# First chunk's attention: turned probabilities in a PSUM bank of their own, copied by ScalarE, and inputs fetched in another order

**Profile.** How to read it: one execution, slowest core, us unless ns; L and a number is a source line. 1 busy time by engine, 2 the same in 40 slices (tenths; PEclk the granted TensorE clock), 3 DMA queues, 4 the chain that set the end, 5 groups by cost and what they waited for, 6 DMA issues and landing times.

```text
span 839.1 us, 13702 instructions
## 1 busy us (share of the span) xinstructions
PE 791.8 (94%) x4674; PEld 677.9 (81%) x4675; DVE 518.0 (62%) x1093; ACT 416.0 (50%) x991; POOL 303.0 (36%) x235
## 2 busy tenths in 40 slices
PE   3789999999999999999999999939999999999995
PEld 3578888888888888888898899837888888888883
DVE  4856665567555765576557334366676767767752
ACT  5578876656765676567666554523113223123000
POOL 4358743324332433343323221624325053253100
PEclk9999999999999999999999999959999999999998
DMA  9851111112110211021101200419363635634110
GB/s 321 278 172 41 36 36 36 35 35 74 35 35 24 83 38 36 18 73 36 36 17 40 101 0 1 139 63 334 130 206 102 230 113 189 223 113 163 51 38 25
DMA packets 33460, 78.78 MB, mean 94 GB/s; under 512 B 3744, under 2 KB 4544, under 8 KB 33408
## 3 DMA queue, kind: packets, MB, share of 16 engines
q1 hardware_dynamic: 18064, 36.38, 13.6%
q10 hardware_dynamic: 12224, 31.46, 10.8%
q0 software_dynamic: 3120, 10.26, 3.1%
HBM read 65.71 MB, written 12.37 MB: 93 GB/s over the span
## 4 chain that ended last, share of the span: by engine, by line
PE 88%; ACT 4%; DVE 3%; issue 2%; DMA 1%; POOL 1%; SPq 0%; DVEq 0%; POOLq 0%; ACTq 0%
PE acc L403 23%; PE ps_h L388 23%; PE ps_h L513 14%; PE acc L532 14%; PE ps_s L354 3%; PE acc L521 2%; PE misc L372 2%; PE ps_s L365 2%; PE misc L421 2%; PE misc L502 1%; ACT ps_s L620 1%; PE misc L414 1%; ACT ps_h L620 1%; DMA mask_sb<-in_masks 1%; ACT u_sb L635 1%
## 5 line engine op out<-in xcount | busy, mean ns | idle before, releaser
L1045 POOL TENSOR_TENSOR g_lo<-u_sb,g_hi 128x384 fp32r<-128x384 f32 x96 | 97.0, 1010 | 293.9 <-DVE g_hi L784 293.7
L388 PE MATMUL ps_h<-xT_hi,w_hi 128*128 128x384 f32 x384 | 133.9, 349 | 1.3 <-DVE xT_lo L767 1.3
L388 PE MATMUL ps_h<-xT_lo,w_hi 128*128 128x384 f32 x384 | 130.2, 339 | 0.0
L388 PE MATMUL ps_h<-xT_hi,w_lo 128*128 128x384 f32 x384 | 130.1, 339 | 0.0
L631 ACT ACTIVATE u_sb<-u_sb 128x384 f32<-128x384 f32 x96 | 50.3, 524 | 155.4 <-DVE u_sb L773 155.4
L403 PE MATMUL acc<-w_hi,g_hi 128*128 128x512 f32 x288 | 119.7, 416 | 2.0 <-ACT rows L646 1.1
L403 PE MATMUL acc<-w_lo,g_hi 128*128 128x512 f32 x288 | 113.1, 393 | 0.0
L403 PE MATMUL acc<-w_hi,g_lo 128*128 128x512 f32 x288 | 112.8, 392 | 0.0
L773 DVE TENSOR_SCALAR u_sb<-ps_h 128x384 f32<-128x384 f32 x96 | 53.5, 557 | 93.3 <-PE ps_h L388 93.3
L1083 POOL TENSOR_TENSOR w_lo<-stage,w_hi 128x1024 f32 (+1 forms) x32 | 75.7, 2395 | 34.7 <-ACT w_hi L581 25.0
L581 ACT ACTIVATE w_hi<-stage 128x1024 f32 (+1 forms) x32 | 31.6, 1048 | 109.0 <-issue 91.1
(11 more groups left out here) (166 smaller groups left out, 1638.5 us busy)
## 6 DMA issues: line engine op xcount, KB each, us to landing
stage<-in_w ACTq DMA_DIRECT2D x32, 512.0 KB, 4.9
stage<-in_pack SPq DMA_DIRECT2D x44, 352.0 KB, 2.9
stage_w<-in_w ACTq DMA_DIRECT2D x28, 512.0 KB, 4.1
x_row<-dispatched_x SPq DMA_DIRECT2D x22, 258.0 KB
w_loaded<-in_w_in SPq DMA_DIRECT2D x8, 512.0 KB, 7.5
w_loaded<-in_w_out SPq DMA_DIRECT2D x8, 512.0 KB, 5.0
dispatched_x<-x2T SPq DMA_DIRECT2D x8, 258.0 KB, 5.4
stage_w<-in_w SPq DMA_DIRECT2D x4, 512.0 KB, 6.6
```

Source lines behind the costliest of these rows:

```text
L388: mm = pe.matmul(ps_h[f % 2][:, 0:CHUNK], w[:, o:o + P], x[:, c % 2, k, :], start=(k == 0 and w is w_hi and x is xT_hi), stop=(k == KD - 1 ...
L1045: nc.gpsimd.tensor_tensor(g_lo[:, n % RING, :], u_sb[:, n % RING, :], g_hi[:, n % RING, :].bitcast(F32), ALU.subtract).then_inc(g_lo_done, 1)
```

**Old kernel.**

| what | us |
|---|---|
| median of three runs | 842.98 |
| span of the profiled execution | 839.1 |
| TensorE busy in the span | 791.8 (94%) |
| first scores product starts | 7.14 |
| scores products of every second group on the chain of waits start | 13.50, 21.11, 28.73, 36.34 |
| last mask pair of the stage ahead of gemm1 (group 8) starts | 41.58 |
| first `gemm1` product starts | 43.97 |

**Task.**

```python
# attention, q, k, v: [4, 8, 576, 64]
scores = scale * np.matmul(q, k.transpose(0, 1, 3, 2))
rel = pos[:, None] - pos[None, :]
mask_plain = (rel >= 0) & (rel < 32)                            # heads 0 to 3
mask_dil = (rel >= 0) & (rel < 32 * 4) & (rel % 4 == 0)         # heads 4 to 7
scores = np.where(masks, scores, -1e9); scores -= max
attn = exp(scores); attn = attn / (sum(attn) + 1e-9)
x = attn @ v                                                    # to [2304, 512]
# MLP
h = x @ w_in                                                    # [2304, 2048]
g = h * tanh(softplus(h))
x = g @ w_out                                                   # [2304, 512]
# eight experts, top-1
e_idx = argmax(x @ w_gate); gate_w = softmax(x @ w_gate)[e_idx]
eom = sigmoid(x @ w_output_gate)
out[mask] = gate_w * eom * (relu(x[mask] @ w1[e]) @ w2[e])      # for each expert e
```

**Modification.** The turned probabilities of the first eight groups go to the bank `acc[2]`, in place of the free columns of the scores' banks. ScalarE copies them, after the exponentials of the next group and ahead of `split_qk`; VectorE's `mask_scores` waits for `probsT_full` instead of following its own copy. The three masks come by three transfers, group 1 by ScalarE's queue, and VectorE's first subtraction no longer stands behind the masks. The three early weight pieces are fetched two groups later and split by ScalarE and GpSimd at groups 3 to 5 instead of 0 to 2.

```diff
--- before.py
+++ after.py
@@ -152,8 +152,10 @@
         ps_s = ctx.enter_context(nc.psum_tensor("ps_s", [P, 2, 512], F32))
         misc = ctx.enter_context(nc.psum_tensor("misc", [P, 512], F32))
         acc = [ctx.enter_context(nc.psum_tensor(f"acc{i}", [P, 512], F32)) for i in range(3)]
-
-        first_in = sem("first_in")
+        turned = acc[2]
+
+        mask_in = [sem(f"mask_in{i}") for i in range(KINDS)]
+        ident_in = sem("ident_in")
         consts_in = sem("consts_in")
         half_set = sem("half_set")
         zeroed = sem("zeroed")
@@ -280,15 +282,23 @@
                     sp.dma_start(to.rearrange("p (k d) -> p k d", k=2),
                                  w_out_v[:, 2 * (n - SET):2 * (n - SET) + 2, :]).then_inc(w_raw[i], 16)
 
+            def load_mask(m):
+                sp.dma_start(mask_sb[:, m, :], masks[m]).then_inc(mask_in[m], 16)
+
             load_group(0)
-            sp.dma_start(ident[:, :], eye).then_inc(first_in, 16)
-            sp.dma_start(mask_sb[:, :, :], masks.rearrange("m q k -> q m k")).then_inc(first_in, 16)
-            for G in range(1, NG):
+            load_mask(FIRST)
+            load_group(2)
+            load_mask(INNER)
+            sp.dma_start(ident[:, :], eye).then_inc(ident_in, 16)
+            load_group(3)
+            load_w(0)
+            load_group(4)
+            load_w(1)
+            for G in range(5, NG):
                 load_group(G)
-                if G <= W_EARLY:
-                    load_w(G - 1)
-            for i in range(W_EARLY, NG - 1):
+            for i in range(2, NG - 1):
                 load_w(i)
+            load_mask(STRADDLE)
             sp.dma_start(tri_sb[:, :, :], tri.rearrange("m q k -> q m k")).then_inc(consts_in, 16)
             sp.dma_start(smalls[:, :], small).then_inc(consts_in, 16)
             sp.dma_start(gate_sb[:, :, :], gates.rearrange("(k p) e -> p k e", p=P)).then_inc(consts_in, 16)
@@ -362,7 +372,8 @@
                     pe.wait_ge(probsT_copied, G)
                 for h in range(HG):
                     at = T_OFF + h % 2 * QP
-                    mm = pe.transpose(ps_s[:, h // 2, at:at + QP], probs_place(G)[:, h, :], ident[0:QP, 0:QP])
+                    to = turned[:, h * QP:(h + 1) * QP] if G < NG else ps_s[:, h // 2, at:at + QP]
+                    mm = pe.transpose(to, probs_place(G)[:, h, :], ident[0:QP, 0:QP])
                 mm.then_inc(probsT_full, 1)
 
             def values(G, bank):
@@ -467,7 +478,7 @@
 
             scores(0)
             scores(1)
-            pe.wait_ge(first_in, 16 * 2)
+            pe.wait_ge(ident_in, 16)
             for G in range(NG + 1):
                 if G > 0:
                     if G > 2:
@@ -624,6 +635,13 @@
                 if G > 1:
                     act.wait_ge(rsum_done, G - 1)
                 nc.scalar.activation(sums_eps[:, r, :], sums[:, r, :], ACT.Copy, bias=1e-9).then_inc(eps_done, 1)
+
+            def copy_turned(G):
+
+                act.wait_ge(probsT_full, G + 1)
+                if G > 0:
+                    act.wait_ge(values_done, G)
+                nc.scalar.activation(probsT[:, :], turned[:, 0:HG * QP], ACT.Copy).then_inc(probsT_copied, 1)
 
             def gate_q(n):
                 u = u_sb[:, n % RING, :]
@@ -677,16 +695,19 @@
                     if c > 0 and st == LOGITS_AT + 1:
                         soft(c - 1)
 
+            act.dma_start(qkv[:, 1, 0:PACK], pack[P:2 * P, :]).then_inc(qkv_in[1], 16)
             nc.scalar.preload_act_table_set("natural_log_exp_and_others")
             act.wait_ge(half_set, 1)
             split_qk(0)
             split_qk(1)
             for G in range(NG + 1):
                 probs_of(G)
+                if G > 0:
+                    copy_turned(G - 1)
                 if G + 2 <= NG + 1:
                     split_qk(G + 2)
-                if G < W_EARLY:
-                    split_mlp(G)
+                if 3 <= G < 3 + W_EARLY:
+                    split_mlp(G - 3)
             for c in range(last):
                 round_(c)
             act.wait_ge(values_done, GROUPS)
@@ -729,6 +750,8 @@
             def mask_scores(G):
                 dve.wait_ge(scores_ready, G + 1)
                 m = mask_of(G)
+                if 2 <= G <= NG:
+                    dve.wait_ge(probsT_full, G - 1)
                 nc.vector.scalar_tensor_tensor(out=probs_place(G).rearrange("q (o j) k -> q o (j k)", o=2),
                                                in0=ps_s[0:QP, :, 0:T_OFF], scalar=SCALE,
                                                in1=mask_sb[:, m:m + 1, :].to_broadcast([QP, 2, HG // 2 * P]),
@@ -888,24 +911,23 @@
             nc.vector.memset(before[:, :, :], 0.0).then_inc(zeroed, 1)
             nc.vector.memset(rows[:, :, D:ROW], 0.0).then_inc(zeroed, 1)
             dve.wait_ge(zeroed, 4)
-            dve.wait_ge(first_in, 16 * 2)
             dve.wait_ge(qk_hi_done, 1)
             nc.vector.tensor_tensor(stage_lo[:, 0, 0:V_OFF], qkv[:, 0, 0:V_OFF], hi_place(0).bitcast(F32), ALU.subtract
                                     ).then_inc(qk_lo_done, 1)
+            dve.wait_ge(mask_in[FIRST], 16)
             mask_scores(0)
+            dve.wait_ge(mask_in[INNER], 16)
             for G in range(NG):
-                if G > 0:
-                    copy_probsT(G - 1)
                 if G + 1 < NG:
                     mask_scores(G + 1)
                 normalise(G)
                 if G > 0:
                     split_x(G - 1, acc[(G - 1) % 2])
-            copy_probsT(NG - 1)
             mask_scores(NG)
             split_x(NG - 1, acc[(NG - 1) % 2])
             normalise(NG)
             dve.wait_ge(consts_in, 16 * 3)
+            dve.wait_ge(mask_in[STRADDLE], 16)
             nc.vector.tensor_copy(ids[:, :], smalls[:, 2 * NT * NE:2 * NT * NE + NT]).then_inc(zeroed, 1)
             dve.wait_ge(zeroed, 5)
             for c in range(NCHUNK):
@@ -1069,8 +1091,8 @@
             subtract_qk(1)
             for G in range(2, NG + 2):
                 subtract_qk(G)
-                if G - 2 < W_EARLY:
-                    subtract_mlp(G - 2)
+                if 3 <= G - 2 < 3 + W_EARLY:
+                    subtract_mlp(G - 5)
             for c in range(NCHUNK):
                 round_(c)
             subtract_g(NCHUNK * NF - 1)
```

**Outcome.**

| | median us | runs |
|---|---|---|
| kernel before, measured beside it | 842.62 (841.63 to 845.3) | 4 |
| changed kernel | 848.83 (847.47 to 850.93) | 4 |

What follows compares the result with a forecast made beforehand. The prediction took nothing as saturated where the change acts: latencies through four engines, one group per 3.8 us, bound it. Start -2.0, loop +4.3 and tail +2.7 gave +5.0 us, 848.0 us, range 843.5 to 851.0.

Steps and rivals of the forecast that it cites:

- What the stage gains or loses passes to the end: First chunk's attention, ahead of the first MLP product: TensorE is always busy afterwards, so its gain or loss reaches the end.
- Start: VectorE's first subtraction, held by the masks until 6.46 with its input ready at 4.47, starts about 2.0 us earlier: -2.0.
- Loop: Attention's repeated step per group: 4.5 us against 3.8 with ScalarE's copy, over six steps from turn 0 to turn 6: +4.3.
- the circle: Per group: copy about 0.55, split 0.57, GpSimd 1.14, scores 1.22, turn 0.85, handovers 0.2; each waits for the one before.
- Weight splits "fit into that period": ScalarE's early splits of the weights were claimed to fit into the 4.5 us per group; no cost given.
- Tail: End of the attention: exponentials of group 8 (1.66), copy and values of group 7 (0.93) run in series: about +2.7.
- Sum: Whole kernel: -2.0 + 4.3 + 2.7 = +5.0 us, giving 848.0 us, or 0.6% slower.
- The strongest way to the other side: turn_probs ends ahead of the exponentials beside it, loop stays 3.8 us: 843.7 us; chance of within 0.5% was 0.36.

**Why the prediction was right.**

The kernel was forecast at 848.0 us, 5.0 us slower, and took 848.83, 6.2 us slower. The main cause of the measured loss is that ScalarE's new copy stands ahead of `split_qk` in its list and behind the last exponentials at the end; it delays the first MLP product by 6.0 us, of which the earlier start gives 1.2 back. With the copy back on VectorE, reading from the scores' banks as before, and every other part of the change kept, the first MLP product started at 42.8 us instead of 48.8, and the kernel took 841.8 us. With ScalarE's copy kept and only its place altered (behind the split in the loop, ahead of the exponentials at the end), the first MLP product started at 41.3 us and the kernel took 839.8 us.

- "What the stage gains or loses passes to the end": right. The kernel before with a bare delay of 6.04 us ahead of the first MLP product ended 6.0 to 6.1 us later at an equal mean granted clock.
- Start, forecast 2.0 us sooner: right in kind, too large. The first scores came 1.24 us sooner (7.14 to 5.90). The forecast took the landing of group 0 as fixed, but the fetch of group 1 was put beside it on a second queue, and ScalarE could begin to split group 0 only 0.65 us later. With group 1 back on the first queue the split of group 0 began 0.43 us earlier. The Trainium skill, "DMA: Bandwidth & Descriptors", section "Issuing engines are not separate DMA queues", says that transfers issued by different engines run on the same 16 engines and interleave; the trace agrees, with those 0.43 us. Between profiles of kernels with the same fetches this start varied by about 0.2 us (4.42 to 4.61 with the second queue, 3.90 and 4.11 without), so the remaining 0.22 us need no further cause.
- Loop, forecast 4.5 us per group and +4.3 in all: the circle was right, its length was not. It is copy, split, subtraction, scores, turn, as forecast, and takes 4.31 us, so six steps cost +3.0. The mis-sized term is the copy: it lasts 0.49 us, but the split behind it starts 0.39 us after the copy does, so on the circle it weighs 0.39 and not 0.55; and the handovers from engine to engine are 0.13 in all, not 0.2. That the order and not ScalarE's load is to blame was shown by putting the split ahead of the copy: the same work, 3.64 us per group, and the first MLP product 4.0 us earlier. The Trainium skill, "PSUM — Partial Sum Buffer", section "Engine vs sequencer instructions", says that the queues of ScalarE, VectorE and GpSimd are strictly first in, first out and that matmuls keep program order. By that rule a wait of the copy holds the split behind it, and the trace agrees: from turn 0 to turn 1 the swap alone took the step from 4.30 to 3.48 us.
- Weight splits "fit into that period": right. At groups 0 to 2 or 3 to 5, the first MLP product starts at 48.75 or 48.77.
- Tail, from turn 6 on: forecast +2.7 (exponentials, copy and values in a row, in place of one VectorE copy, come to 2.6), measured +2.95, and in that order. With the copy of group 7 ahead of the exponentials of group 8 the first MLP product started 3.3 us sooner (48.77 to 45.44), with that one instruction moved.
- Sum: -1.2 + 0.1 + 3.0 + 2.95 = +4.8 us, against a forecast of +5.0. The start was forecast 0.8 us too good, the loop 1.3 us too bad and the tail 0.25 us too good, so that the sum came within 0.2 us is luck; that each part had the right sign and cause is not. The other 1.4 us of the measured 6.2 were in no term: they are runs in which TensorE was granted less clock on average, and came with a bare delay of the old kernel too.

The strongest way to the other side was that the turn would end ahead of the exponentials beside it, so that the copy would find its input ready. It did not: ScalarE waited 6.3 us in all, over seven copies, for the turned probabilities.

What stays open is why some kernels had more runs at a lower granted clock. The mean was 0.985 or more in 2 of 10 runs of the changed kernel, 1 of 6 of the delayed one and 37 of 74 of the kernel before. A late first MLP product does not explain it alone, as the kernel with three edits (both moves of the copy, and group 1 on the first queue), whose first MLP product started at 40.8 us, had 2 of 12.

**What to carry to other kernels.**

Moving a short copy to an idle engine is decided by what stands behind it in that engine's list, not by how idle the engine is: follow what the copy waits for, and what waits behind the copy, and see whether the two meet. Here the move took work from a VectorE that was not full (busy 3.2 us of every 3.8 in the loop before, 2.9 of every 4.3 after) and lost 6.0 us by order; with the split ahead of the copy and the last copy ahead of the last exponentials, the same move made the kernel faster than before, 839.8 us, ratio 0.9968 [0.9952, 0.9983]. Trace the new order through every engine for a circle, since opening one can close another: with turn and scores swapped on TensorE the copy left the chain, and the loop still took 4.36 us, through mask and normalise.

**What the runs showed of the hardware.**

- A mean granted clock of 0.985 or 0.981 in different executions of the same kernel goes with spans of 839.5 or 842.3 us. In one profile of the changed kernel the stretch from 180 to 190 us was granted 0.83, in the middle of TensorE's unbroken work, with 56 TensorE instructions in it beside 69 and 70 in its neighbours; in another profile of the same kernel it was granted 1.00 and held 65. It cost 1.6 us.
- ScalarE copies 128 x 384 float32 from PSUM to SBUF in 0.49 us, and its next instruction starts 0.1 us ahead of the end; VectorE took 0.56 for the same copy.
- A memset of 128 x 512 by VectorE takes 0.48 us, and 0.66 us from one to the next when each waits for the one before by a semaphore.
